# One VectorE operation in place of two at the end of an ELU, in an attention and two-MoE kernel

**Trace summary.** One profiled execution on the slowest core, in us unless ns is written; L12 is line 12 of the kernel. 1 busy time (PEld: TensorE's weight loads), 2 busy tenths in 40 slices (PEclk: granted clock), 3 DMA queues, 4 the chain that ended last, 5 costly groups with the idle time before them and its releaser, 6 DMA issues.

```text
span 1769.9 us, 23443 instructions
## 1 busy us (share of the span) xinstructions
PE 1749.9 (99%) x9816; PEld 1433.6 (81%) x9816; DVE 705.8 (40%) x1116; ACT 462.1 (26%) x747; POOL 81.2 (5%) x34
## 2 busy tenths in 40 slices
PE   7999999999999999999999999999999999999999
PEld 6788888888888888888888888888888888888887
DVE  6666555656555555655721212121212212121211
ACT  4433332323232323333431212121212112121211
POOL 3310000000000000001330000000000000000000
PEclk9999999999999999999999999999999999999999
DMA  8002020202010100103320101010010101010000
GB/s 345 25 7 90 1 95 0 89 6 89 6 71 24 65 29 6 53 0 119 102 89 1 48 1 47 0 47 0 0 47 0 47 0 47 0 47 0 24 0 24
DMA packets 18750, 74.88 MB, mean 42 GB/s; under 512 B 2080, under 2 KB 2080, under 8 KB 15392
## 3 DMA queue, kind: packets, MB, share of 16 engines
q1 hardware_dynamic: 18144, 73.41, 11.6%
q10 hardware_dynamic: 576, 1.05, 0.2%
HBM read 55.57 MB, written 18.87 MB: 42 GB/s over the span
## 4 chain that ended last, share of the span: by engine, by line
PE 96%; DVE 3%; ACT 1%; DMA 0%; issue 0%; ACTq 0%
PE banks L580 92%; PE banks L562 1%; PE banks L543 1%; DVE act L471 1%; PE banks L550 1%; DVE act L473 0%; ACT act_hi L302 0%; ACT act L296 0%; DVE act_lo L475 0%; ACT weights L264 0%; DVE act L463 0%; DMA qk_in<-in_qk 0%; DVE rowsum_eps L436 0%; PE banks L602 0%; DVE probs L441 0%
## 5 line engine op out<-in xcount | busy, mean ns | idle before, releaser
L580 PE MATMUL banks<-x_hi,weights 128*128 128x512 f32 x2864 | 887.1, 391 | 1.2 <-DVE act L473 1.2
L580 PEld LDWEIGHTS banks<-x_hi,weights 128*128 128x128 f32 x2864 | 535.2, 188 | 113.3 <-DVE act L473 1.4
L580 PE MATMUL banks<-x_lo,weights 128*128 128x512 f32 x1432 | 557.8, 390 | 0.0
L580 PE MATMUL banks<-act_hi,weights 128*128 128x512 f32 x1152 | 362.0, 395 | 0.5 <-DVE act_lo L475 0.5
L580 PEld LDWEIGHTS banks<-x_lo,weights 128*128 128x128 f32 x1432 | 269.1, 188 | 56.3
L580 PE MATMUL banks<-weights,act_hi 128*128 128x512 f32 x864 | 266.0, 389 | 0.0
L580 PEld LDWEIGHTS banks<-act_hi,weights 128*128 128x128 f32 x1152 | 211.6, 188 | 44.7 <-DVE act_lo L475 0.9
L497 DVE TENSOR_TENSOR act<-act,banks 128x512 f32<-128x512 f32 x108 | 74.3, 688 | 417.4 <-PE banks L580 413.5
L580 PE MATMUL banks<-act_lo,weights 128*128 128x512 f32 x576 | 224.9, 391 | 0.0
L580 PEld LDWEIGHTS banks<-weights,act_hi 128*128 128x128 f32 x864 | 162.2, 188 | 33.8
L356 ACT ACTIVATE act_hi<-act 128x512 fp32r<-128x512 f32 x108 | 68.4, 633 | 457.2 <-PE banks L580 395.9
(11 more groups left out here) (44 smaller groups left out, 579.3 us busy)
## 6 DMA issues: line engine op xcount, KB each, us to landing
qk_in<-in_qk SPq DMA_DIRECT2D x36, 512.0 KB, 5.8
y_scratch<-stage SPq DMA_DIRECT2D x9, 1024.0 KB, 5.0
stage<-y_scratch SPq DMA_DIRECT2D x9, 1024.0 KB, 6.5
raw<-in_w SPq DMA_DIRECT2D x12, 768.0 KB, 4.3
raw<-in_w SPq DMA_DIRECT2D x16, 512.0 KB, 12.4
v_rows<-in_v SPq DMA_DIRECT2D x32, 256.0 KB, 5.8
out<-v_rows SPq DMA_DIRECT2D x8, 1024.0 KB, 4.7
v_rows<-in_v ACTq DMA_DIRECT2D x4, 256.0 KB, 6.7
```

The lines of the kernel that those rows point to most:

```text
L580: last = nc.tensor.matmul(dst, stationary, moving, start=start and j == 0, stop=stop and j == 2)
```

**Starting point.**

| | before |
|---|---|
| time, median of 3 runs | 1772.51 us (1772.29 to 1773.1) |
| profiled execution, its own time | 1772.53 us |
| its span | 1769.9 us |
| TensorE matmuls, busy | 1749.9 us (99%) |
| VectorE, busy | 705.8 us (40%), 1116 instructions |
| ScalarE, busy | 462.1 us (26%) |
| GpSimd, busy | 81.2 us (5%), 34 instructions |

**Reference program.**

```python
def _attn_ref(q, k, v):            # (8, 8, 576, 64), chunks of 64
    scores = scale * np.matmul(q_c, k_c.transpose(0, 1, 2, 4, 3))
    scores = scores - np.max(scores, axis=-1, keepdims=True)
    attn = np.exp(scores)
    attn = attn / (np.sum(attn, axis=-1, keepdims=True) + 1e-09)
    out = np.matmul(attn, v_c)

def _moe_ref(x, w_in, w_out):      # (4608, 512) x (512, 2048) x (2048, 512)
    h = x @ w_in
    g = np.where(h > 0.0, h, 1.0 * (np.exp(np.minimum(h, 0.0)) - 1.0))
    return g @ w_out

def _moe2_ref(x, w_gate, w_val, w_out):   # (4608, 512) x (512, 1536), back to 512
    gate = 1.0 / (1.0 + np.exp(-(x @ w_gate)))
    return (gate * (x @ w_val)) @ w_out
```

**Change tried.** Before, VectorE takes one from exp(min(h, 0)) in place, waits for that to be written, and then adds max(h, 0). After, one operation does exp(min(h, 0)) - 1 and takes the larger of that and h. For h > 0 that is the larger of h and 0; for h <= 0, exp(h) - 1 is at least h. The semaphore between the two operations goes away.

```diff
-        h_done, min_done, elu_exp, elu_less1, g_ready = (sem("h_done"), sem("min_done"), sem("elu_exp"),
-                                                          sem("elu_less1"), sem("g_ready"))
+        h_done, min_done, elu_exp, g_ready = sem("h_done"), sem("min_done"), sem("elu_exp"), sem("g_ready")
...
                         dve.wait_ge(elu_exp, n + 1)
-                        nc.vector.tensor_scalar(half, half, -1.0, None, ALU.add).then_inc(elu_less1, 1)
-                        dve.wait_ge(elu_less1, n + 1)
-                        nc.vector.scalar_tensor_tensor(half, pre[:, :], 0.0, half, ALU.max, ALU.add).then_inc(g_ready, 1)
+
+                        nc.vector.scalar_tensor_tensor(half, half, -1.0, pre[:, :], ALU.add, ALU.max).then_inc(g_ready, 1)
                         dve.wait_ge(g_hi_ready, n + 1)
```

**Outcome.** About level: a run takes 0.33% less time than it did.

The kernel with the change took 1766.61 us (median of 8 runs, 1766.06 to 1766.90), the kernel before 1772.40 us (median of 8, 1771.37 to 1773.10). The ratio is 0.9967, 95% interval 0.9956 to 0.9978: 5.8 us, or 0.33%, faster. The profiled execution took 1766.13 us, its span is 1763.7 us, 6.2 us less than before.

What follows compares the result with a forecast made beforehand. TensorE was taken to bound the kernel, busy for 1749.9 of 1769.9 us. The gains 0.5 + 3.0 + 0.5 + 1.6 = 5.6 us gave 1766.9 us, range 1765.6 to 1769.2.

Steps and rivals of the forecast that it cites:

- Off the path elsewhere: Steady part, TensorE without waits between 52 and 840 us and after 885 us: VectorE's saved 81.7 us are hidden, buying nothing.
- The long wait goes completely: TensorE's wait of 2.98 us for the probabilities at 50.88 us: gone, as VectorE's chain loses 4.9 us; 3.0 us gained.
- The new operation does not inherit the delay: ELU blocks on the chain from 27.8 us: the fused operation stays near 0.70 us while GpSimd works on the weights.
- The clock: Right after the wait at 50.88 us: without it no fall to 0.51, transposes and 24 matmuls 1.6 us shorter.
- The two small terms: TensorE's waits at 30.43 us, to shrink by 0.5 us, and near 879 us, where 0.5 us goes.
- The feared way to slower: ScalarE reaches a weight rounding before its block lands; TensorE gets a longer wait and clock fall: 1776 us; slower 0.02.

**Why the prediction was right.**

**The main cause.** The kernel went from 1772.4 to 1766.6 us because four of the 144 ELU blocks, the first four of the first tile, were on the path that sets the end. There VectorE was late with the probabilities of the next tile's attention, and TensorE stood still for 2.98 us, until 50.9 us. It was late because the removed operation, 0.43 us long where GpSimd was idle, took 1.68, 1.69 and 1.08 us in three of the four blocks, where GpSimd was at work. With the change in these four blocks alone the kernel took 1767.68 us, beside 1772.17 us for the kernel before; with the change in all blocks but these four it took 1771.5 us, and the wait was 2.97 us. The wait itself is 2.98 us of the gain, and the slow stretch behind it another 1.6 us in the profiled execution.

**Off the path elsewhere: right but for 0.3 us.** The prediction held that the 82 us taken from VectorE buy nothing where TensorE has no wait, and saw none between 52 and 840 us. With the change in the 140 other blocks alone the medians differ by 0.7 us, the traces by 0.9. Most of that is the wait near 879 us; the rest, 0.3 us, is in two groups of scores at 80.6 and 99.2 us that the prediction had passed over.

**The long wait goes completely: right, with less to spare than reckoned.** It was argued from four pieces of the removed operation, 4.9 us together, on a chain that had to gain 2.98 us plus the 0.5 us by which TensorE comes sooner. After the change the four transposes have no wait; with only two blocks changed the wait was 1.30 us. But VectorE came 3.8 us sooner to the probabilities (from 50.13 to 46.36 us), and not 4.9 us: once it was faster, it and ScalarE had to wait for TensorE, 0.36 and 0.83 us. It is done at 47.05 us, and TensorE starts the transposes at 47.25 us. The subtraction had left 1.4 us of room (4.9 - 3.5), and 0.2 to 0.3 us were there.

**The new operation does not inherit the delay: right.** The removed operation read and wrote SBUF alone, and took 0.43 us where GpSimd was idle but 1.67 us, and later up to 3.22 us, where it started while GpSimd worked on the weights: it ended 0.28 us after GpSimd's instruction. Of the four pieces on the chain three were beside GpSimd, where the prediction counted two; the third is the one of 1.08 us. The one that stays reads PSUM too, and takes 0.69 us beside GpSimd or not. With two operations per block, both of this kind, VectorE was busier than before by 16 us and the kernel took 1768.17 us, 4.0 us less than before. So the shorter time of the blocks beside GpSimd gives most of the gain; one operation in place of the two took 1766.61 us, which leaves some 1.6 us for doing without the second. The Trainium skill, "SBUF — State Buffer", section "SBUF: two separate sides", says that a port pair shared by VectorE and GpSimd is held for a whole instruction and that the loser waits; that the removed operation ended only after GpSimd's, 0.28 us behind it, agrees. The skill's "VectorE: DVE Perf Modes", section "Mode 2×_2P", adds that an operation with one SBUF tensor as its source can use both ports and one with a PSUM source cannot, which fits 0.43 against 0.69 us.

**The clock: right as a mechanism, 0.2 us of it misnamed.** The prediction counted 1.6 us for a fall of the granted clock to 0.51 (of the two levels the one of 1.2 GHz), which came at 50.5 us, near the end of TensorE's 2.98 us without work. After the change the granted clock is 1.00 throughout that stretch. With the wait cut to 1.30 us it was 1.00 too, yet the transposes and the 24 matmuls behind it took 6.14 us against 5.92 us without a wait: 0.2 us are the restart after a wait, 1.4 us (7.56 - 6.14) the clock. The Trainium skill, "TensorE: Matmul & The Clock Gate", section "What's actually happening", has the array clocked at 1.2 GHz when idle and 2.4 GHz when busy; the fall at the end of the long wait agrees. The 1.6 us are the price in the one profiled execution, though. Of 31 runs of the kernel before, 16 have a mean granted clock of 0.999, as the profiled one has, and a median of 1772.51 us; 15 have 1.000 and 1771.62 us. So in about half of its runs the kernel before seems to lose some 0.9 us less to the clock; no trace of such a run is kept. Of the 38 runs of the kernels whose trace has a wait of 1.30 us or none, 37 have 1.000.

**The two small terms: one as counted, one too small.** The wait for the ELU's result at 30.4 us fell from 1.24 to 0.73 us, as counted (0.5 us). The wait for a remainder at 879 us is gone, but it had cost 0.8 us, not the 0.5 us of idle time that was counted. In that stretch the next matmul starts 0.23 us after one like that of 878.11 us; there it started 0.86 us after it, 0.6 us late, and the twelve from 878.97 us on took 2.85 us where twelve take 2.72 after the change: another 0.1 us.

**The feared way to slower.** ScalarE, released sooner, was to reach a rounding of weights before its block had landed and to give TensorE a new wait. It did not come: TensorE has no wait after the change that it had not before.

**The sum.** 0.5 + 3.0 + 0.5 + 1.6 = 5.6 us was forecast and 5.8 us measured in the medians; between the two traces it is 6.2 us. That the medians agree within 0.2 us is in part luck: two things left out add 0.6 us, and the smaller loss to the clock in half of the runs of the kernel before probably takes some of it back. First, the groups of scores at 80.6 and 99.2 us stood 0.07 to 0.08 us behind the matmuls before them and took 0.69 instead of 0.62 us, together 0.3 us, and both are gone after. Second, from 777.6 us to the end of the chain's last long piece at 1766.0 us the kernel before needed 988.4 us for what takes 987.6 after: 0.8 us, 0.3 us more than the idle time near 879 us, and what that wait cost from start to start. These are smaller than the 1.7 us over which the eight runs of the kernel before spread. Why the scores waited 0.07 us is not shown, as the profile names no releaser; the pauses are there in every trace in which the later blocks have the old two operations, and in none in which they have the new one, or the new one and a second that reads PSUM.

**What to carry to other kernels.**

Where TensorE is busy for 99% of the span, find the stretches in which it waits, and price a change of another engine by the few instances of its instruction on the chain there, at their own durations: the mean of 568 ns hid instances of 430, 1670 and 3220 ns. An operation of VectorE such as this addition, which reads and writes SBUF alone, can be the longer choice while GpSimd is at work, though it is the shorter one elsewhere; a trace of both engines side by side shows it, operation by operation, as the sum over rows was not delayed. Look at what follows a long wait: its restart and its fall of the clock are gained together with it, and the fall need not be there in every execution. Price a wait from start to start of TensorE's instructions, as the idle time alone was 0.3 us short at 879 us. And when an engine is sped up, ask where it will next wait itself: of 4.9 us taken off VectorE's way here, 3.8 us arrived.

**What the runs showed of the hardware.**

- The clock's fall does not come at a fixed moment after the same wait: after 2.98 us without work the transposes already took 1.12 us, after 2.97 us (the two operations kept in the first four blocks alone) they took 0.66 us and the low clock, 0.54, was seen from 52 to 55 us. The stretch behind cost 7.56 us in the first and 7.73 us (0.66 + 7.07) in the second.
- A small operation is delayed beside GpSimd as a large one is. The addition of 1e-9 to a 128x8 tile took 0.17 us in the median and up to 2.09 us, and it stood on the same chain (2.05 us of it) before TensorE's long wait. It ends with GpSimd's instruction: at 49.86 us, GpSimd's at 49.83. It is still there after the change (43.99 us, 2.09 us long), where it is off the path.
- Another kind is delayed too: a subtraction with two SBUF tensors as its sources, 0.69 us in the median, took 2.84 us at 889.86 us in the kernel before, where it started while GpSimd was at work from 885.17 to 892.14 us. The sum over rows, with one SBUF source, took 0.69 us wholly inside 2.36 us of GpSimd's.
